# Expert stage head: one signal per cleared tail, held weight requests, splits behind relu and x halves

## The chip, the cores and the metric

One core of one Trainium2 chip. The metric is the time of one execution in device microseconds; the kernel before has a median of 712.32 us over three runs (707.57, 712.32, 713.63).

## The reference, cut to what matters

```python
x = attention(q, k, v)                      # 1536 tokens x 512, local window + block summaries
xn = x / (norm(x) + 1e-6); en = emb / (norm(emb) + 1e-6)
logits = xn @ en.T / tau
expert_idx = argmax(logits, axis=1)         # 8 experts, one for each token
gate = softmax(logits)[arange(N), expert_idx]
for e in range(8):                          # w1[e] 512x1024, w2[e] 1024x512
    rows = expert_idx == e
    y[rows] = gate[rows] * (relu(x[rows] @ w1[e]) @ w2[e])
h = y @ w_in                                # 512x2048
g = P(h) / Q(h)                             # a cubic over a quadratic in |h|
out = g @ w_out                             # 2048x512
```

## The kernel before, in words

All products are made from float32 values split into a high and a low half, three products (high x high, high x low, low x high) for each. ScalarE (ACT) casts the high half, VectorE (DVE) subtracts it from the source for the low half (helper `lo_of`, line 1240, so all low halves carry that line).

**Stages.** Attention over 12 tiles of 128 tokens runs to about 172 us of the span. Each finished tile of x is scattered by POOL to `x_by_slot` in HBM (`scatter`, line 648), one region for each expert. Behind the last token of each expert the region is cleared by an indirect DMA of zeros (`clear_tail`, line 652), because the expert stage reads whole tiles of 128 rows. Then comes the expert stage (19 tiles, `MAXT`), then the last network in 48 units (lines 1763 and 1778).

**A tile of the expert stage.** `tile_b(i)` on TensorE (PE) has this order: `g1(i+1, 0)` (12 matmuls, line 1705: first half of the hidden layer of the *next* tile), transposes of the hidden rows of tile i (line 1493), `g1(i+1, 1)` (12 matmuls), `x_transposes(i+2)` (4 transposes, line 1493), `g2(i)` (24 matmuls, line 1726). `g1` waits for both halves of w1 of its expert (`half_ready[0]`), `g2` for both of w2 (`half_ready[1]`). Head: `g1(0)` in both halves, hidden transposes, half of `g2(0)`, `x_transposes(1)`, the other half of `g2(0)`, `g1(1)`, `x_transposes(2)`, then the loop. The first tile is made in the program outside the loop (`first_tile`).

**Weights.** One expert is four chunks of 1 MB: 0 and 1 are w1 (`raw_early`), 2 and 3 are w2 (`raw_late`), with one buffer for each. `W` has two slots, for the expert at work and for the next. A chunk goes SP request, landing, ACT cast (`split_hi`, line 865), DVE low half (`split_lo`), and only then may SP request the next chunk into that buffer (`load_half`, line 483). SP issues in program order: of expert e+1 chunks 0 and 1, then of expert e chunks 2 and 3. Expert 0 is loaded and split by POOL during attention. If tile i+1 is the first of its expert (`If(new1)`), tile i splits chunks 0 and 1 of the expert after that one; if tile i is the first of its expert (`If(new)`), tile i splits chunks 2 and 3 of the next.

**Order on ACT in `tile_b(i)`:** high halves of the transposed hidden rows (`HT`, line 945), splits of chunks 0 and 1, `relu(i+1)` (line 876, one for each half of g1), `x_hi(i+2)` (line 870), splits of chunks 2 and 3, copy of the result to `yo` (line 973). **On DVE:** low halves of `HT`, small work in tiles 1 to 4 (`gates` and others), low halves of chunks 0 and 1, `x_lo(i+2)`, low halves of chunks 2 and 3.

**POOL at the head:** scatter of tile 11, tails 1 to 3 (all on one semaphore, `zeroed`), a wait for all scatters, a wait for the table of tiles, a wait for all three tails, `load_x(1)`, `load_x(2)` (rows of tiles 1 and 2, line 683), tails 4 to 7, `load_x(3)`, then the stores of y.

**SP at the head:** rows of tile 0 (line 478), a wait for the end of attention's products, chunks 0 and 1 of expert 1, waits for `bx_mm`, all scatters and all square sums, chunks 2 and 3 of expert 1, chunks 0 and 1 of expert 2, then the loop.

Of the kernel before, what the change touches and what calls it, by code (L numbers as in the profile page):

```python
# [34 lines left out]
AHEAD = 3  # L35
# [3 lines left out]
def moe_mlp_kernel(nc, q, k, v, emb, tau, w1, w2, w_in, w_out, a_coef, b_coef, out):  # L39
    B, H, S, D = q.shape  # L40
    E, DM, F = w1.shape
# [19 lines left out]
    MAXT = NT + E - 1  # L61
# [12 lines left out]
    with ctx:  # L74
        ctx.enter_context(nc.allow_low_precision("float32r halves carry float32 exactly"))

        def sem(name):
            return ctx.enter_context(nc.semaphore(name))
# [173 lines left out]
        PER = CHUNKS // 2  # L252
        pool_chain, dve_chain = sem("pool_chain"), sem("dve_chain")
        ident_ready, mask_ready, consts_ready, cleared = sem("ident_ready"), sem("mask_ready"), sem("consts_ready"), sem("cleared")
        zero_set, zeroed, zidx_ready = sem("zero_set"), sem("zeroed"), sem("zidx_ready")
        emb_square, emb_log, emb_root, en_ready = sem("emb_square"), sem("emb_log"), sem("emb_root"), sem("en_ready")
        eT_mm, eb_ready = sem("eT_mm"), sem("eb_ready")
        k_hi, k_lo, kt_mm, kt_act, kt_dve = sem("k_hi"), sem("k_lo"), sem("kt_mm"), sem("kt_act"), sem("kt_dve")
# [134 lines left out]
        def _(sp):  # L393
# [83 lines left out]
            sp.wait_ge(scattered, 16 * (NT - 2))  # L477
            sp.dma_start(xg[0], xs[0:P, :]).then_inc(x0_in, 16)
            sp.wait_ge(pv_mm, UNITS)
            def load_half(e, half):  # L480
                for c in range(half * PER, (half + 1) * PER):
                    sp.wait_ge(half_ready[half], (e - 1) * PER + c % PER + 1)
                    sp.dma_start(raw_tile(c, F if c < 2 else DM), expert_chunk(e, c)).then_inc(raw_in[c], 16)

# [2 lines left out]
                    sp.wait_ge(half_ready[half], (E - 1) * PER + c % PER + 1)  # L487
                    sp.dma_start(raw[c], win_v[:, c, :]).then_inc(raw_in[c], 16)

            load_half(1, 0)  # L490
            sp.wait_ge(bx_mm, 1)
            sp.wait_ge(scattered, 16 * NT)
            sp.wait_ge(ss_done, NT)
            load_half(1, 1)
            load_half(2, 0)
            with sp.Fori(2, E - 1) as e:
# [17 lines left out]
        def _(pool):  # L514
# [136 lines left out]
            def clear_tail(e, done):  # L651
                G_.indirect_dma_start(out=xs, out_offset=bass.IndirectOffsetOnAxis(ap=zidx[:, e:e + 1], axis=0),
                                      in_=VA[:, 0, :], in_offset=None).then_inc(done, 16)
# [18 lines left out]
            pool.wait_ge(zero_set, 1)  # L672
            pool.wait_ge(zidx_ready, 1)
            for e in range(1, AHEAD + 1):
                clear_tail(e, zeroed)
            pool.wait_ge(scattered, 16 * NT)
            pool.wait_ge(tab_ready, 1)

# [30 lines left out]
                                      in_=ost[:, T % CT, :], in_offset=None).then_inc(o_out[T % 2], 16)  # L709

            for i in range(1, AHEAD):
                pool.wait_ge(zeroed, 16 * AHEAD)
                load_x(i)
            for e in range(AHEAD + 1, E):
                clear_tail(e, zeroed)
            for i in range(MAXT):
                if i == 1:
                    pool.wait_ge(zeroed, 16 * (E - 1))
                if i + AHEAD < MAXT - 1:
                    load_x(i + AHEAD)  # L720
                if i == 0:
                    pool.wait_ge(crow_ready, 1)
                store_y(i)
                if i == MAXT - 5:
                    load_x(MAXT - 1)
                if i == FIRST_PLACED:
                    pool.wait_ge(gate_ready, 1)
                    pool.wait_ge(c_at_ready, 1)
                if FIRST_PLACED <= i < FIRST_PLACED + SORTED // 2:
                    place_gates(2 * (i - FIRST_PLACED))  # L730
                    place_gates(2 * (i - FIRST_PLACED) + 1)
                if i == FIRST_PLACED + SORTED // 2 + 1:
                    pool.wait_ge(gates_out, 16 * SORTED)
                    pool.dma_start(placed[:, :, :], gs.rearrange("(t p) c -> p t c", p=P)).then_inc(placed_in, 16)
                if i == MAXT - 5:
                    pool.wait_ge(token_ready, 1)
                    pool.wait_ge(y_out, 16 * (MAXT - 4))
                    for T in range(X2_SLOTS):
                        load_x2(T)
                if i == MAXT - 4:  # L740
                    load_x2(CT - 1)
# [13 lines left out]
        def _(act):  # L755
# [184 lines left out]
            def tile_b(i, here, after):  # L940
                new, e, other = here
                act.wait_ge(g2_mm, i + 1)
                for half in range(2):
                    act.wait_ge(ht_mm, i * 2 + half + 2)
                    A_.copy(HT[:, HI, half * BANK:(half + 1) * BANK], bank[2 + half][:, :]).then_inc(ht_hi, 1)  # L945
                if i == 2:
                    act.wait_ge(shifted, 1)
                    A_.activation(LG3[:, :, :], LG2[:, :, :], ACT.Exp).then_inc(exps_done, 1)
                if i < MAXT - 1:
                    new1, e1, other1 = after  # L950
                    with act.If(new1):
                        split_hi(e1, other1, 0)
                        split_hi(e1, other1, 1)
                if i < MAXT - 1:
                    relu(i + 1)
                if i + 2 < MAXT:
                    x_hi(i + 2)
                if i == MAXT - 2:
                    for tt in range(CT):
                        x2_hi(0, tt)  # L960
                with act.If(new):
                    split_hi(e, other, 2)
                    split_hi(e, other, 3)
                if i == MAXT - 2:
                    for j in range(4):
                        wout_hi(j)
                if i == MAXT - 1:
                    unit(0)
                    unit(1)
                act.wait_ge(g2_mm, i + 2)  # L970
                if i > 0:
                    act.wait_ge(y_out, i * 16)
                A_.copy(yo[:, :], bank[5][:, :]).then_inc(y_sb, 1)  # L973

            def first_tile(after):
                act.wait_ge(g2_mm, 1)
                for half in range(2):
                    act.wait_ge(ht_mm, half + 2)
                    A_.copy(HT[:, HI, half * BANK:(half + 1) * BANK], bank[2 + half][:, :]).then_inc(ht_hi, 1)
                split_hi(0, 1, 1)  # L980
                x_hi(1)
                new1, e1, other1 = after
                with act.If(new1):
                    split_hi(e1, other1, 0)
                    split_hi(e1, other1, 1)
                relu(1)
                x_hi(2)
                split_hi(0, 1, 2)
                split_hi(0, 1, 3)
                act.wait_ge(g2_mm, 2)  # L990
                A_.copy(yo[:, :], bank[5][:, :]).then_inc(y_sb, 1)
# [20 lines left out]
        def _(dve):  # L1012
# [401 lines left out]
            def tile_b(i, here, after):  # L1414
                new, e, other = here
                for half in range(2):
                    dve.wait_ge(ht_hi, i * 2 + half + 1)
                    cols = slice(half * BANK, (half + 1) * BANK)
                    lo_of(HT[:, LO, cols], bank[2 + half][:, :], HT[:, HI, cols]).then_inc(ht_lo, 1)
                if i == 1:  # L1420
                    gates()
                if i == 2:
                    gates2()
                if i == 3:
                    places()
                if i == 4:
                    early_places()
                if i < MAXT - 1:
                    new1, e1, other1 = after
                    with dve.If(new1):  # L1430
                        split_lo(e1, other1, 0)
                        split_lo(e1, other1, 1)
                if i + 2 < MAXT:
                    x_lo(i + 2)
                if i == MAXT - 2:
                    for tt in range(CT):
                        x2_lo(0, tt)
                with dve.If(new):
                    split_lo(e, other, 2)
                    split_lo(e, other, 3)  # L1440
                if i == MAXT - 3:
                    for T in range(CT):
                        gated(T)
                if i == MAXT - 2:
                    for j in range(4):
                        wout_lo(j)
                if i == MAXT - 1:
                    unit(0)
                    unit(1)

            def first_tile(after):
                for half in range(2):
                    dve.wait_ge(ht_hi, half + 1)
                    cols = slice(half * BANK, (half + 1) * BANK)
                    lo_of(HT[:, LO, cols], bank[2 + half][:, :], HT[:, HI, cols]).then_inc(ht_lo, 1)
                split_lo(0, 1, 1)
                x_lo(1)
                counts()
                rows_in_order()
                new1, e1, other1 = after  # L1460
                with dve.If(new1):
                    split_lo(e1, other1, 0)
                    split_lo(e1, other1, 1)
                x_lo(2)
                split_lo(0, 1, 2)
                split_lo(0, 1, 3)

# [389 lines left out]
```

## Time and profile before

| | |
|---|---|
| runs | 707.57, 712.32, 713.63 us; median 712.32 |
| profiled execution | 706.86 us, its span 705.4 us |
| PE busy | 671.7 us, 95% of the span |
| DVE, ACT, POOL busy | 490.1, 410.2, 160.7 us |
| head of the expert stage | about 176 to 220 us of the span |
| tiles 2 to 8 | about 220 to 303 us |
| last network | about 424 us to the end |

Times within the text are microseconds from the start of the span of the profiled execution. A row of the timeline gives the start, the duration, the engine, the line, the operation, output and inputs, the number of instructions merged, and in brackets the idle time before it with what ended it. An engine's idle time matters only where it lies on the chain of work that ended last.

### The profile page before, as it was taken

How to read it: one execution, taken by the hardware profiler on the slowest of the kernel's cores; microseconds unless marked ns; L12 is line 12 of the kernel's file. 1: busy time of each engine (PE TensorE's matmuls, PEld its weight loads, DVE VectorE, ACT ScalarE, POOL GpSimd, SP SyncE). 2: the span in 40 equal slices, each digit the busy share in tenths (PEclk: the TensorE clock that was granted, in tenths of full speed). 3: DMA queues.
4: the chain of work that ended last, by engine and by line, in shares of the span. 5: the costliest groups of instructions: out<-in, count | busy, mean ns of one | idle time of the engine just before them, and what ended most of it. 6: DMA issues, size and time to landing. Idle time of an engine off the chain costs nothing.

```text
span 705.4 us, 11254 instructions
## 1 busy us (share of the span) xinstructions
PE 671.7 (95%) x3326; PEld 535.4 (76%) x3326; DVE 490.1 (69%) x980; ACT 410.2 (58%) x774; POOL 160.7 (23%) x213
## 2 busy tenths in 40 slices
PE   4788999999689999999999999999999999999997
PEld 4566777776568887788888888888888888888885
DVE  7565676667567686323313447999989899898886
ACT  6464656655356675444324546876666666676664
POOL 3349899613500011230101201100111000020000
PEclk9999999999989999999999999999999999999999
DMA  8599989534873999228504610100011000010001
GB/s 290 120 327 215 216 223 211 141 93 135 335 268 144 348 337 349 73 44 284 180 31 141 216 33 32 45 1 30 16 31 45 1 16 0 1 60 1 1 0 59
DMA packets 57730, 89.80 MB, mean 127 GB/s; under 512 B 32304, under 2 KB 32320, under 8 KB 56392
## 3 DMA queue, kind: packets, MB, share of 16 engines
q1 hardware_dynamic: 49704, 64.91, 29.9%
q0 software_dynamic: 7520, 24.15, 10.5%
q8 instruction: 30, 0.49, 0.3%
q14 instruction: 28, 0.23, 0.1%
q10 hardware_dynamic: 448, 0.02, 0.0%
HBM read 63.50 MB, written 16.63 MB: 114 GB/s over the span
## 4 chain that ended last, share of the span: by engine, by line
PE 77%; DMA 10%; ACT 4%; DVE 4%; POOL 2%; SPq 1%; issue 1%; DVEq 0%; ACTq 0%; POOLq 0%
PE bank L1763 19%; PE bank L1778 18%; PE bank L1726 10%; PE bank L1705 10%; PE bank L1493 8%; DMA raw_late<-in_moe_w_dram 4%; PE bank L1602 4%; PE bank L1576 3%; PE bank L1601 3%; ACT weights L865 2%; DMA raw_early<-in_moe_w_dram 2%; DVE weights L1240 2%; DMA kraw<-in_k_dram 2%; PE bank L1619 2%; DMA qraw<-in_q_dram 1%
## 5 line engine op out<-in xcount | busy, mean ns | idle before, releaser
L1763 PE MATMUL bank<-X2T,weights 128*128 128x512 f32 x576 | 143.1, 397 | 0.0
L1778 PE MATMUL bank<-weights,G 128*128 128x512 f32 x576 | 139.4, 391 | 1.8 <-DVE G L1240 1.8
L1778 PEld LDWEIGHTS bank<-weights,G 128*128 128x128 f32 x576 | 108.0, 188 | 26.4 <-DVE G L1240 2.6
L1763 PEld LDWEIGHTS bank<-X2T,weights 128*128 128x128 f32 x576 | 107.7, 188 | 24.9
L1726 PE MATMUL bank<-weights,HT 128*128 (+1 forms) x456 | 112.7, 402 | 2.4 <-DVE HT L1240 2.4
L1705 PE MATMUL bank<-weights,XT 128*128 (+1 forms) x432 | 109.8, 404 | 3.3 <-DVE XT L1240 3.2
L1726 PEld LDWEIGHTS bank<-weights,HT 128*128 128x128 f32 x456 | 85.2, 190 | 22.4 <-issue 3.1
L1705 PEld LDWEIGHTS bank<-weights,XT 128*128 128x128 f32 x432 | 80.4, 190 | 22.8 <-issue 3.7
L917 ACT ACTIVATE qd<-bank,coef 128x512 f32<-128x512 f32 x48 | 33.0, 688 | 75.9 <-PE bank L1763 75.7
L813 ACT ACTIVATE es<-es,nmx 128x182 f32<-128x182 f32 x96 | 42.5, 444 | 49.3 <-DVE nmx L1112 48.3
L1240 DVE TENSOR_TENSOR HT<-bank,HT 128x512 fp32r<-128x512 f32 x38 | 24.4, 684 | 66.6 <-ACT HT L945 49.5
L690 POOL DMA_DIRECT2D y_in_order<-yo x19 | 10.6, 559 | 193.5 <-ACT yo L973 179.2
L1240 DVE TENSOR_TENSOR weights<-raw_late,weights 128x2048 f32 (+2 forms) x20 | 41.3, 2076 | 17.7 <-ACT weights L865 17.7
L1384 DVE SCALAR_TENSOR_TENSOR qd<-sq,absb,qd 128x512 f32<-128x512 f32 x48 | 36.1, 751 | 23.1 <-ACT sq L918 23.1
L1112 DVE CUSTOM_DVE_ANT_0 es<-bank,mask 128x182 f32<-128x182 f32 x96 | 31.3, 339 | 27.3 <-PE bank L1576 26.8
L1240 DVE TENSOR_TENSOR weights<-raw_early,weights 128x2048 f32 (+2 forms) x20 | 40.9, 2076 | 11.7 <-ACT weights L865 8.8
L945 ACT CAST HT<-bank 128x512 fp32r<-128x512 f32 x36 | 19.3, 590 | 36.9 <-PE bank L1493 36.9
L865 ACT CAST weights<-raw_late 128x2048 f32 (+1 forms) x16 | 30.4, 1913 | 14.9 <-DMA raw_late<-in_moe_w_dram 14.9
L925 ACT ACTIVATE pb<-bank,ncoef 128x512 f32<-128x512 f32 x48 | 37.8, 787 | 0.0
L1401 DVE SCALAR_TENSOR_TENSOR pb<-pb,ncoef,rr 128x512 f32<-128x512 f32 x48 | 36.1, 752 | 1.7
L1394 DVE SCALAR_TENSOR_TENSOR pb<-pb,ncoef,bank 128x512 f32<-128x512 f32 x48 | 35.9, 747 | 1.7
L927 ACT ACTIVATE rr<-qd,onep 128x512 f32<-128x512 f32 x48 | 34.7, 723 | 1.5 <-DVE qd L1384 1.5
(244 smaller groups left out, 1121.9 us busy)
## 6 DMA issues: line engine op xcount, KB each, us to landing
raw_early<-in_moe_w_dram SPq DMA_DIRECT2D x14, 1024.0 KB
raw_late<-in_moe_w_dram SPq DMA_DIRECT2D x14, 1024.0 KB
KWs<-KW SPq DMA_DIRECT2D x48, 182.0 KB, 3.5
y_in_order<-yo POOLq DMA_DIRECT2D x19, 256.0 KB
xg<-x_by_slot POOLq DMA_DIRECT2D x18, 256.0 KB, 6.1
x_all<-in_moe_w_dram POOLq DMA_DIRECT2D x8, 512.0 KB, 5.7
x_by_slot<-x_all SPq DMA_DIRECT2D x1, 3328.0 KB, 14.4
kraw<-in_k_dram SPq DMA_DIRECT2D x3, 1024.0 KB, 8.3
```

The lines of the kernel that those rows point to most:

```text
L813: A_.activation(e_, e_, ACT.Exp, bias=nmx[:, slot:slot + 1], scale=-1.0, accum_out=sums[:, T % 2, 2 * p + i:2 * p + i + 1]).then_inc(exp_d ...
L865: A_.copy(W[:, bass.ds(other, 1), HI, c * CH:(c + 1) * CH].rearrange("p s n -> p (s n)"), raw[c]).then_inc(half_hi[c // PER], 1)
L925: A_.activation(pb[s], h, ACT.Identity, bias=ncoef[:, 2:3], scale=ncoef[:, 3:4]).then_inc(lin_done, 1)
L1240: return V.tensor_tensor(out_, src, hi.bitcast(F32), ALU.subtract)
L1384: V.scalar_tensor_tensor(q_, h2, absb[:, 1:2], q_, ALU.mult, ALU.add).then_inc(q_done, 1)
L1394: V.scalar_tensor_tensor(g_, g_, ncoef[:, 1:2], h, ALU.add, ALU.mult).then_inc(h_read, 1)
L1401: V.scalar_tensor_tensor(g_, g_, ncoef[:, 0:1], r_, ALU.add, ALU.mult).then_inc(g_sb, 1)
L1493: return T_.transpose(dst, src, ident[0:rows, 0:rows])
L1705: last = T_.matmul(bank[half][:, :], x_t(i)[:, xa, kc * P:(kc + 1) * P], weights(par, wa, kc * F + half * BANK), start=(kc == 0 and n_ == ...
L1726: last = T_.matmul(bank[5][:, :], HT[:, ha, fc * P:(fc + 1) * P], weights(par, wa, KC * F + fc * DM), start=(fc == 0 and n_ == 0), stop=(f ...
L1763: last = T_.matmul(bank[6 + f % 2][:, :], W[:, 0, wa, kc * F2 + f * P:kc * F2 + (f + 1) * P], X2T[c % 2][:, xa, kc * C_TOK:(kc + 1) * C_TO ...
L1778: last = T_.matmul(bank[tt][:, :], G[:, f % 2, ga, tt * P:(tt + 1) * P], W[:, 1, wa, f * DM:(f + 1) * DM], start=(f == 0 and n_ == 0), sto ...
```

## The change

- `zeroed_of[0..2]`: tails 1, 2 and 3 signal a semaphore each; `load_x(1)` waits for tail 1, `load_x(2)` for tail 2, `load_x(3)` for tail 3; the wait for tails 4 to 7 counts those alone.
- SP requests chunk 0 of expert 1 as before, chunk 1 only after `bx_mm` (the x rows of tile 0 are transposed), and chunks 2 and 3 of expert 1 and all that follows only once the rows of tile 1 have landed (`xg_in[1]`).
- ACT: `relu(i+1)` and `x_hi(i+2)` come ahead of the splits of chunks 0 and 1, in `first_tile` and in every `tile_b`. DVE: `x_lo(i+2)` comes ahead of the low halves of chunks 0 and 1.

```diff
--- before.py
+++ after.py
@@ -253,6 +253,7 @@
         pool_chain, dve_chain = sem("pool_chain"), sem("dve_chain")
         ident_ready, mask_ready, consts_ready, cleared = sem("ident_ready"), sem("mask_ready"), sem("consts_ready"), sem("cleared")
         zero_set, zeroed, zidx_ready = sem("zero_set"), sem("zeroed"), sem("zidx_ready")
+        zeroed_of = [sem(f"zeroed_of{e}") for e in range(1, AHEAD + 1)]
         emb_square, emb_log, emb_root, en_ready = sem("emb_square"), sem("emb_log"), sem("emb_root"), sem("en_ready")
         eT_mm, eb_ready = sem("eT_mm"), sem("eb_ready")
         k_hi, k_lo, kt_mm, kt_act, kt_dve = sem("k_hi"), sem("k_lo"), sem("kt_mm"), sem("kt_act"), sem("kt_dve")
@@ -477,8 +478,8 @@
             sp.wait_ge(scattered, 16 * (NT - 2))
             sp.dma_start(xg[0], xs[0:P, :]).then_inc(x0_in, 16)
             sp.wait_ge(pv_mm, UNITS)
-            def load_half(e, half):
-                for c in range(half * PER, (half + 1) * PER):
+            def load_half(e, half, first=0):
+                for c in range(half * PER + first, (half + 1) * PER):
                     sp.wait_ge(half_ready[half], (e - 1) * PER + c % PER + 1)
                     sp.dma_start(raw_tile(c, F if c < 2 else DM), expert_chunk(e, c)).then_inc(raw_in[c], 16)
 
@@ -487,10 +488,12 @@
                     sp.wait_ge(half_ready[half], (E - 1) * PER + c % PER + 1)
                     sp.dma_start(raw[c], win_v[:, c, :]).then_inc(raw_in[c], 16)
 
-            load_half(1, 0)
+            sp.dma_start(raw_tile(0, F), expert_chunk(1, 0)).then_inc(raw_in[0], 16)
             sp.wait_ge(bx_mm, 1)
+            load_half(1, 0, 1)
             sp.wait_ge(scattered, 16 * NT)
             sp.wait_ge(ss_done, NT)
+            sp.wait_ge(xg_in[1], 16)
             load_half(1, 1)
             load_half(2, 0)
             with sp.Fori(2, E - 1) as e:
@@ -672,7 +675,7 @@
             pool.wait_ge(zero_set, 1)
             pool.wait_ge(zidx_ready, 1)
             for e in range(1, AHEAD + 1):
-                clear_tail(e, zeroed)
+                clear_tail(e, zeroed_of[e - 1])
             pool.wait_ge(scattered, 16 * NT)
             pool.wait_ge(tab_ready, 1)
 
@@ -709,13 +712,15 @@
                                       in_=ost[:, T % CT, :], in_offset=None).then_inc(o_out[T % 2], 16)
 
             for i in range(1, AHEAD):
-                pool.wait_ge(zeroed, 16 * AHEAD)
+                pool.wait_ge(zeroed_of[i - 1], 16)
                 load_x(i)
             for e in range(AHEAD + 1, E):
                 clear_tail(e, zeroed)
             for i in range(MAXT):
+                if i == 0:
+                    pool.wait_ge(zeroed_of[AHEAD - 1], 16)
                 if i == 1:
-                    pool.wait_ge(zeroed, 16 * (E - 1))
+                    pool.wait_ge(zeroed, 16 * (E - 1 - AHEAD))
                 if i + AHEAD < MAXT - 1:
                     load_x(i + AHEAD)
                 if i == 0:
@@ -947,14 +952,14 @@
                     act.wait_ge(shifted, 1)
                     A_.activation(LG3[:, :, :], LG2[:, :, :], ACT.Exp).then_inc(exps_done, 1)
                 if i < MAXT - 1:
+                    relu(i + 1)
+                if i + 2 < MAXT:
+                    x_hi(i + 2)
+                if i < MAXT - 1:
                     new1, e1, other1 = after
                     with act.If(new1):
                         split_hi(e1, other1, 0)
                         split_hi(e1, other1, 1)
-                if i < MAXT - 1:
-                    relu(i + 1)
-                if i + 2 < MAXT:
-                    x_hi(i + 2)
                 if i == MAXT - 2:
                     for tt in range(CT):
                         x2_hi(0, tt)
@@ -979,12 +984,12 @@
                     A_.copy(HT[:, HI, half * BANK:(half + 1) * BANK], bank[2 + half][:, :]).then_inc(ht_hi, 1)
                 split_hi(0, 1, 1)
                 x_hi(1)
+                relu(1)
+                x_hi(2)
                 new1, e1, other1 = after
                 with act.If(new1):
                     split_hi(e1, other1, 0)
                     split_hi(e1, other1, 1)
-                relu(1)
-                x_hi(2)
                 split_hi(0, 1, 2)
                 split_hi(0, 1, 3)
                 act.wait_ge(g2_mm, 2)
@@ -1425,13 +1430,13 @@
                     places()
                 if i == 4:
                     early_places()
+                if i + 2 < MAXT:
+                    x_lo(i + 2)
                 if i < MAXT - 1:
                     new1, e1, other1 = after
                     with dve.If(new1):
                         split_lo(e1, other1, 0)
                         split_lo(e1, other1, 1)
-                if i + 2 < MAXT:
-                    x_lo(i + 2)
                 if i == MAXT - 2:
                     for tt in range(CT):
                         x2_lo(0, tt)
@@ -1457,11 +1462,11 @@
                 x_lo(1)
                 counts()
                 rows_in_order()
+                x_lo(2)
                 new1, e1, other1 = after
                 with dve.If(new1):
                     split_lo(e1, other1, 0)
                     split_lo(e1, other1, 1)
-                x_lo(2)
                 split_lo(0, 1, 2)
                 split_lo(0, 1, 3)
```

## Rows read from the trace of the kernel before

**Rows 1.** The page, chain of work that ended last, by engine
```profile
PE 77%; DMA 10%; ACT 4%; DVE 4%; POOL 2%; SPq 1%; issue 1%; DVEq 0%; ACTq 0%; POOLq 0%
```

**Rows 2.** The chain in order of time: start us, us, what
```profile
188.74 11.34 DMA raw_early<-in_moe_w_dram
```

**Rows 3.** Timeline of PE, expert stage (columns as told above)
```profile
185.06 3.03 PE L1726 MATMUL bank<-weights,HT 128*128 128x512 f32 x12 [1.10 <-DVE HT L1240]
191.67 0.66 PE L1493 MATMUL bank<-ident,xg 128*128 128x128 f32 x4 [3.58 <-DMA xg<-x_by_slot]
192.08 4.59 PE L1726 MATMUL bank<-weights,HT 128*128 128x512 f32 x12
...
205.36 4.36 PE L1705 MATMUL bank<-weights,XT 128*128 x12 [2.66 <-DVE XT L1240]
...
213.85 5.85 PE L1726 MATMUL bank<-weights,HT 128*128 x24
...
244.61 3.07 PE L1705 MATMUL bank<-weights,XT 128*128 x12
...
277.99 5.86 PE L1726 MATMUL bank<-weights,HT 128*128 x24 [0.75 <-DVE HT L1240]
```

**Rows 4.** Timeline of POOL: tails 1 and 3, rows of tile 1
```profile
175.40 0.97 POOL L652 DMA_INDIRECT x_by_slot<-VA,zidx  x1 [0.30 <-issue]
...
177.99 0.97 POOL L652 DMA_INDIRECT x_by_slot<-VA,zidx  x1 [0.30 <-issue]
184.68 0.58 POOL L683 DMA_DIRECT2D xg<-x_by_slot  x1 [5.72 <-issue]
```

**Rows 5.** Landing from issue: tile 0's rows (168.69), tail 1, tail 3, tile 1's rows
```profile
DMA to landing us min/median/max: 2.7/2.7/2.7
...
DMA to landing us min/median/max: 5.3/5.3/5.3
...
DMA to landing us min/median/max: 5.1/5.1/5.1
...
DMA to landing us min/median/max: 7.0/7.0/7.0
```

**Rows 6.** SP's timeline: the first requests behind all scatters
```profile
181.29 0.92 SPq L483 DMA_DIRECT2D raw_late<-in_moe_w_dram  x2
```

**Rows 7.** A stretch: PE, PEld, DVE, ACT, POOL busy, granted clock, DMA share, GB/s
```profile
58.00:60.00 2.00, 2.00 (x12) 1.41 (x12) 0.47 (x4) 0.54 (x2) 1.59 (x7) 1.00 0.97 224
```

**Rows 8.** Stretches, PE alone: us, busy, granted clock, DMA share, GB/s
```profile
193.50:194.00 0.50, 0.50 (x3) 0.50 1.06 434
...
208.00:208.50 0.50, 0.50 (x3) 0.50 1.01 418
```

**Rows 9.** Timeline of PE, attention: a gap behind which the clock stayed
```profile
57.99 0.32 PE L1576 MATMUL bank<-KW,QS 128*128 128x182 f32 x1 [2.11 <-DMA KWs<-KW]
```

**Rows 10.** Timeline of ACT: head, then tiles 2, 3, 8 and 15
```profile
200.18 1.91 ACT L865 CAST weights<-raw_early 128x2048 f32 x1 [2.56 <-DMA raw_early<-in_moe_w_dram]
...
223.03 1.08 ACT L945 CAST HT<-bank 128x512 fp32r<-128x512 f32 x2 [2.58 <-PE bank L1493]
...
235.54 1.07 ACT L945 CAST HT<-bank 128x512 fp32r<-128x512 f32 x2 [2.71 <-PE bank L1493]
...
300.53 1.07 ACT L945 CAST HT<-bank 128x512 fp32r<-128x512 f32 x2 [2.71 <-PE bank L1493]
...
388.22 1.07 ACT L945 CAST HT<-bank 128x512 fp32r<-128x512 f32 x2 [2.71 <-PE bank L1493]
...
392.37 3.72 ACT L865 CAST weights<-raw_late 128x2048 f32 x2
```

**Rows 11.** Timeline of DVE: head, then tile 3
```profile
205.37 4.49 DVE L1240 TENSOR_TENSOR weights<-raw_late,weights 128x2048 fp32r<-128x2048 f32 x2 [0.22 <-ACT weights L865]
211.14 1.29 DVE L1240 TENSOR_TENSOR HT<-bank,HT 128x512 fp32r<-128x512 f32 x2 [1.27 <-ACT HT L945]
...
239.31 4.49 DVE L1240 TENSOR_TENSOR weights<-raw_early,weights 128x2048 f32 x2 [0.37 <-DVE gate_id L1317]
```

## The prediction

> **What bounds the kernel now.** I read the page's chain first: 77% of the span is PE and 10% DMA [rows 1], so a change is worth what it moves on PE, and the DMA share says where PE is held. In order of time, the DMA pieces lie in the expert stage; the one of the head is chunk 1 of expert 2, requested at 188.74 and landed 11.34 later, at 200.08 [rows 2]. Then PE's timeline: in the head it waits 1.10, 3.58 and 2.66 us [rows 3], for low halves, for the rows of tile 1, and for the x halves of tile 2. Behind the second and third wait the granted clock lies at the lower level, 1.2 GHz: 0.50 at 193.5 and at 208.0 [rows 8]. From 205.36 PE goes on almost without a gap to the end, so what the head saves stays saved unless tiles 2 to 8 give it back. Those I read by ACT's HT rows: tile 2 at 223.03, tile 3 at 235.54 (a tile without a stall: 12.51), tile 8 at 300.53 [rows 10]. Six tiles took 77.5 where 6 x 12.51 is 75.1: 2.4 us are lost there, 0.75 of it in the gap at 277.99 [rows 3], where low halves stand behind weight chunks that landed late.
>
> **Head, the rows of tile 1.** Tail 1 lands at 175.40 + 5.3 = 180.7, tail 3 at 177.99 + 5.1 = 183.1 [rows 4, 5]. The load goes out at 184.68 [rows 4], 1.6 behind tail 3 (register load and issue). With a signal for each tail the last of its waits is for the scatter of tile 11; SP, which waits for the same, is released at 181.29 [rows 6]. So the load goes at 181.3 + 1.6 = 182.9, 1.8 earlier: the separate signals are worth no more than that. Its flight was 7.0 with weights requested just ahead of it, while tile 0's rows took 2.7 [rows 5]. These are the two bounds. I take 2.7: weights are held, and chunk 1, now requested at about 175.3, is through by then (1.05 MB of it and as much of scatter and tails, at the 418 GB/s of [rows 8], is 5.0 us). The rows land at 185.6 (189.9 by the other bound). The Trainium skill, page DMA: Bandwidth & Descriptors, Queues, rings and completion order, says that each DMA engine goes round-robin between its queues packet by packet. By that rule 0.26 MB on POOL's queue beside SP's would get half the rate and need some 1.3 us, an estimate, where 0.6 would do alone; the hold would then be worth under 1 us. The trace doesn't agree, 7.0 against 2.7, so the sum goes by the rows.
>
> PE's first half of g2(0) starts at 185.06 as before (nothing in front of it moves) and takes 2.8, so the transposes of tile 1 start at 187.9 instead of 191.67: 3.8 gained. The second half takes 4.59 now behind the lower clock, 3.03 in the first half [rows 3]: 1.56 gained. g1(1) then runs to about 196.8, transposes of tile 2 to 197.2, then relu, x_hi and x_lo (0.6 and 0.7) no longer have splits ahead of them, and g1(2, 0) starts at about 198.8 against 205.36. The lead is 6.5 us here, and the wait in front is 1.6 instead of 2.66.
>
> **What is late next: w2 of expert 1.** g2(1) needs the low halves of chunks 2 and 3 of expert 1, and DVE has chunks 0 and 1 of expert 2 ahead of them in its program. Those can't start before x_lo(2), and chunk 1 lands late: held requests start at 185.6 instead of 181.29. From 187 on there remain 4 x 1.05 MB, 1.05 of tails 4 to 7 and some 0.4 of x rows, 5.6 MB at 418 GB/s: 13.4 us, with the completion about 200.7; before it was 200.08. Then a cast of 1.91 [rows 10], 0.2 of hand-over, three low halves at 2.25 (4.49 for two) and half of the HT pair of 1.29 [rows 11]: 200.7 + 1.9 + 0.2 + 6.75 + 0.65 = 210.2, against g2(1) at 213.85 [rows 3]. PE is ready at 198.8 + 2.8 + 0.9 + 2.8 + 0.4 = 205.7 and waits 4.5, more than the 3.58 behind which the clock fell. So once more 1.56 is lost. **Head: 213.85 - 210.2 - 1.6 = 2.0 us gained.** Bounds: 4.2 gained if chunk 1 is in when ACT is free (209.7) and the clock stays; with the 7.0 flight everything held lands 4.3 later and the head gives 2.0 - 4.3, 2.3 lost.
>
> **Loop, the moved splits.** In `tile_b(i)` ACT now waits for g1(i+1, 1) and the transposes of tile i+2 before the splits. Where the splits start then is seen in tile 15, where late chunks already stand behind x_hi: 392.37 - 388.22 = 4.15 behind the HT start [rows 10], not 1.0. First cast done at 4.15 + 1.91, hand-over 0.2, two low halves 4.49: ready 10.75 behind HT. PE wants them, where tiles i+1 and i+2 both are first of an expert, at 244.61 - 235.54 = 9.07 [rows 3, 10]; now they are ready at 239.31 + 4.49 = 243.8 [rows 11], 0.8 ahead of need, so the cover is thin and the move breaks it. Stall 1.7. By the splits in ACT's timeline, tiles 1, 3, 4, 5, 6, 10 and 15 are first of an expert; the pairs are (3,4), (4,5), (5,6): **three stalls, 5.0 us**. Bounds: nothing if the stall replaces gaps that tiles 3 to 7 have anyway beyond the 2.4, and 5.0 + 3 x 1.56 = 9.7 if each wait lowers the clock. I take it unlowered: behind a wait of 2.11 [rows 9] the next stretch is at 1.00 [rows 7]. In exchange the tiles stretch to 14.2, four chunks and 0.5 MB of rows need 11.3 at 418 GB/s, so the chunks are in when wanted and the **2.4 lost before go**. Chunks 2 and 3 end at 10.75 + 4.5 = 15.25; g2 wants HT low halves 12.51 + 3.35 behind: 0.65 spare after them at most, no stall and no reserve.
>
> **Edits at nothing:** three semaphores and the POOL waits for tails 2 and 3 (landed by 183.1, with the load of tile 1 and its issue ahead of them; without that cover 1 us at tile 2's rows); the wait for tails 4 to 7 (POOL waits for y anyway until 208). Queued behind SP's new wait are chunks 2 and 3, then all later requests, priced above. Later tiles keep a spare: no other pair of firsts, and PE waits for neither relu nor x_hi there.
>
> **Sum.** -2.0 + 5.0 - 2.4 = +0.6 us, a span of 706.0 and 707.5 for the profiled execution's 706.86. That execution is 5.5 under the median and the four known times mean 710.1; between both I place before at 711.2 and forecast 711.8. What can be told from no change is about 1%, 7 us.
>
> **Rivals.**
> - *The splits stay hidden* (14%). Were the low halves ready by 9.07, or were the stalls to lie in gaps that are there, 5.0 falls away: -4.4, and -6.5 with the clock up and chunk 1 early at the head. For it: waits in tiles 5 to 7 exist [rows 3]. Against: 0.8 of spare for 2.4 of delay. 705 to 707.
> - *The clock falls at the three waits* (13%), the other side: each 1.6 to 1.7 us wait in front of g1(4,0), g1(5,0), g1(6,0) is followed by a stretch at 1.2 GHz, 1.56 each as in [rows 3]: +0.6 + 4.7 = +5.3, 716.5; with the waits at 2.3 or more (chunks landing late) it passes 1%, +7. Decides: whether a wait under 2.11 can lower it; 2.66 did, 2.11 and 1.10 didn't. The Trainium skill, page TensorE: Matmul & The Clock Gate, What's actually happening, says that the gate's window is free-running, so that the place of a gap counts too. By that rule one in three falling would give +2.2; the trace shows only that 2.11 was safe once.
> - *The hold starves the head* (15%): tile 1's rows take 7.0 all the same and the four chunks come 4.3 later: +4.9, 716.
> - *The hold and signals do nothing* (8%): rows of tile 1 still land at 190 or later by something I don't see, with the weights on time; the head gains 0, the loop costs 2.6: 714.
> - My sum within 2 us: 50%.
>
> **The numbers.** 711.8; own range 706 to 717 by the runs' spread. With the rivals 704 to 719. Faster by over 1% needs 7 us, which only the first rival nears: 0.11 with the runs' scatter. Slower by over 1%: the second and third at their ends, or together, 0.19. Within 1%: 0.70.
>
> **What would show it.** Right: rows of tile 1 in flight under 4 us; no PE gap before their transposes and clock 1.00 there; a gap of 4 to 5 before g2(1) behind DVE's HT, with 0.5 clock after it; three gaps of about 1.7 in front of g1 at tiles 4, 5, 6, ended by DVE weights; none before g2(6). Wrong: no such three gaps, or the train of four chunks landing well past 201.

## The result: slower by 1.7%, and where the trace has it

The changed kernel takes 724.52 us (median of 6 runs), the kernel before 710.97 in the same six comparisons; the ratio is 1.0166, 95% interval 1.0102 to 1.0231, some 11.8 us. The medians lie 13.6 us apart; the ratio is smaller because it compares the means of the fast runs, and the changed kernel's slowest run, 729.55 us, is not one of them. Forecast was 711.8, in a range of 704 to 719, with 0.19 for slower by over 1%.

The profiled executions differ by more, 723.9 against 705.4. Of these 18.5 us, 5.1 lie ahead of anything that was changed: g1(0) starts at 181.75, not 176.69. Over the fourteen kernels profiled in this study that start lies between 176.7 and 182.8, and between 176.7 and 180.9 in the five that have no edit anywhere ahead of it. So all stages are measured from the start of g1(0). "HT cast of tile 2" is the start of ACT's cast of tile 2's hidden rows behind it, "tiles 2 to 8" the time from that cast to the one of tile 8:

| | g1(0) starts | HT cast of tile 2 | tiles 2 to 8 | tile 8 to end |
|---|---|---|---|---|
| before | 176.7 | +46.3 | 77.5 | 404.9 |
| after | 181.8 | +51.5 | 84.8 | 405.9 |

The head lost 5.2 where 2.0 were to be gained, the loop 7.3 where 2.6 were to be lost, and 1.0 came behind tile 8, where nothing was forecast. PE's timeline of the changed kernel, in the places of [rows 3]:

```profile
190.29 3.03 PE L1731 MATMUL bank<-weights,HT 128*128 128x512 f32 x12 [1.27 <-DVE HT L1245]
193.58 0.65 PE L1498 MATMUL bank<-ident,xg 128*128 128x128 f32 x4 [0.26 <-DMA xg<-x_by_slot]
193.99 3.05 PE L1731 MATMUL bank<-weights,HT 128*128 128x512 f32 x12
...
204.68 3.06 PE L1710 MATMUL bank<-weights,XT 128*128 x12 [1.60 <-issue]
...
222.36 7.54 PE L1731 MATMUL bank<-weights,HT 128*128 x24 [10.50 <-DVE HT L1245]
...
244.13 3.06 PE L1710 MATMUL bank<-weights,XT 128*128 x12 [1.71 <-DVE weights L1245]
...
258.62 3.06 PE L1710 MATMUL bank<-weights,XT 128*128 x12 [1.70 <-DVE weights L1245]
...
273.48 4.61 PE L1710 MATMUL bank<-weights,XT 128*128 x12 [2.08 <-DVE weights L1245]
...
308.82 5.87 PE L1731 MATMUL bank<-weights,HT 128*128 x24 [1.40 <-DVE HT L1245]
```

The wait for tile 1's rows is gone (0.26, was 3.58), and g1(2,0) starts 22.9 behind g1(0), not 28.7: 5.7 us ahead. Then g2(1) waits 10.5 us and all of that and more is gone. Behind it stand the three gaps in front of g1 of tiles 4, 5 and 6. The chain of waits says what the 10.5 are made of (start, us, what):

```profile
180.46 8.51 DMA x_by_slot<-VA,zidx
...
190.58 2.96 DMA xg<-x_by_slot
...
195.25 17.37 DMA raw_early<-in_moe_w_dram
...
212.73 1.91 ACT weights L870
```

Tail 1 flies 8.5 us (5.3 in [rows 5]), so the rows are asked for 8.8 behind g1(0), later than before (8.0). They fly 3.0 instead of 7.0. Then the held weights set out, and chunk 1 of expert 2 is 17.4 us on its way. Behind its cast DVE still has three low halves to make, its own and the two of expert 1's w2, before the HT low halves that g2(1) wants:

```profile
214.80 2.29 DVE L1245 TENSOR_TENSOR weights<-raw_early,weights 128x2048 f32 x1 [1.24 <-ACT weights L870]
217.01 4.49 DVE L1245 TENSOR_TENSOR weights<-raw_late,weights 128x2048 fp32r<-128x2048 f32 x2
221.41 1.28 DVE L1245 TENSOR_TENSOR HT<-bank,HT 128x512 fp32r<-128x512 f32 x2
```

SP's timeline has the request that was at 181.29 [rows 6], 4.6 behind g1(0), at 11.9 behind it; ACT's has the casts of chunks 0 and 1 of expert 2, the second at 31.0 behind g1(0), 23.5 before [rows 10]:

```profile
193.69 0.95 SPq L484 DMA_DIRECT2D raw_late<-in_moe_w_dram  x2
```

```profile
209.16 1.91 ACT L870 CAST weights<-raw_early 128x2048 f32 x1 [5.41 <-DMA raw_early<-in_moe_w_dram]
212.73 1.90 ACT L870 CAST weights<-raw_early 128x2048 f32 x1 [1.66 <-DMA raw_early<-in_moe_w_dram]
```

### The profile page after: what moved, and what is told of

Same layout as the page of the kernel before. It is cut to its first block, busy times and chain, and to the rows that moved or that the text cites. A ratio compares the mean times of both kernels' runs of the same rounds, so it can differ in the third digit from the quotient of the medians.

```text
span 723.9 us, 11255 instructions
## 1 busy us (share of the span) xinstructions
PE 679.1 (94%) x3326; PEld 540.1 (75%) x3326; DVE 490.2 (68%) x980; ACT 410.5 (57%) x774; POOL 161.4 (22%) x213
## 4 chain that ended last, share of the span: by engine, by line
PE 76%; DMA 10%; DVE 5%; ACT 4%; issue 3%; SPq 1%; DVEq 1%; POOL 0%; POOLq 0%; ACTq 0%
PE bank L1768 19%; PE bank L1783 17%; PE bank L1731 9%; PE bank L1710 9%; PE bank L1498 9%; PE bank L1607 4%; PE bank L1581 4%; DMA raw_early<-in_moe_w_dram 3%; PE bank L1606 3%; DMA raw_late<-in_moe_w_dram 3%; DVE weights L1245 3%; ACT weights L870 2%; DMA kraw<-in_k_dram 2%; PE bank L1624 2%; PE bank L1514 1%
## 5 line engine op out<-in xcount | busy, mean ns | idle before, releaser
L693 POOL DMA_DIRECT2D y_in_order<-yo x19 | 10.6, 559 | 205.1 <-ACT yo L978 184.8
L881 ACT ACTIVATE hr<-bank 128x512 f32<-128x512 f32 x38 | 22.8, 606 | 34.3 <-PE bank L1710 34.3
```

## The experiments

Two theories at first. **S**: the order of the splits costs most, in the loop. **R**: the held requests do, by making weights late from the head on. The changed kernel is exactly the sum of four parts: tail signals, held requests, new order in the first tile, new order in the loop. Results, with the stages in us from the same marks as above and the ratio to the kernel before with its 95% interval:

| run | ratio | HT tile 2 | tiles 2 to 8 | 8 to end |
|---|---|---|---|---|
| before | 1 | 46.3 | 77.5 | 404.9 |
| 1. order only, both places | 1.0135 (1.0068-1.0203) | 49.6 | 84.1 | 407.3 |
| 2. signals and holds only | 1.0054 (1.0022-1.0087) | 53.4 | 77.4 | 404.8 |
| 3. signals only | 1.0003 (0.9966-1.0039) | 46.9 | 77.3 | 404.8 |
| 4. changed, loop order undone | 1.0035 (0.9995-1.0076) | 48.1 | 76.4 | 404.9 |
| 5. loop order only | 1.0114 (1.0041-1.0187) | 44.6 | 84.1 | 407.2 |
| 6. as 4, chunk 1 not held | 1.0004 (0.9965-1.0042) | 47.7 | 77.2 | 404.8 |
| 7. signals, w2 first | 1.0114 (1.0071-1.0156) | 45.8 | 79.3 | 406.0 |
| 8. as 7, transposes later | 1.0013 (0.9986-1.0041) | 45.3 | 78.8 | 404.8 |
| 9. as 8, and SP's order | 0.9914 (0.9885-0.9943) | 40.2 | 77.7 | 404.8 |
| 10. loop order except in tiles 2-4 | 1.0061 (1.0028-1.0095) | 47.2 | 78.6 | 406.1 |
| 11. first tile's order only | 1.0043 (1.0009-1.0077) | 44.9 | 76.8 | 404.8 |
| 12. as 9, first tile's order undone | 1.0022 (0.9991-1.0053) | 45.2 | 80.6 | 406.0 |

**1. Order only**, on ACT and DVE, first tile and loop (written short):

```diff
-    (splits of chunks 0, 1)      # ACT; DVE alike
     relu(i + 1)
     x_hi(i + 2)
+    (splits of chunks 0, 1)
```

> The kernel before with only the new order on ACT and DVE (relu and x halves ahead of the splits of chunks 0 and 1, in the first tile and in the loop); requests and tail signals as before. Theory S (the splits cost it): tiles 2 to 8 take 84 to 85 us between their HT casts instead of 77.5, with PE gaps of 1.7 to 2.1 in front of g1 of tiles 4, 5, 6; the head (start of g1(0) to g1 of tile 3) costs 1 to 3 us more, because the low halves of w2 of expert 1 now end near 215 on the scale of before and not 209.9. In all +8 to +10 us. Theory R (the held requests cost it): the loop takes 78 to 80 and the head is even; in all under +3.

Measured 49.6 to tile 2 (46.3 before), 84.1 for tiles 2 to 8, the three gaps at 1.65, 1.70, 2.08, and g1 of tile 3 at 45.7. S holds, in size too.

**2. Tail signals and held requests only.**

> The kernel before with only the tail signals and the held requests; order of splits as before. Theory S: tiles 2 to 8 take 77.5 +- 1 us; the head costs 5 to 8, because chunk 1 of expert 2 lands some 31 us behind the start of g1(0) (23.4 before) and relu(1), x_hi(2) stand behind its split: g1(2,0) starts 35 to 36 behind g1(0) instead of 28.7. In all +5 to +8. Theory R (requests cost nearly all of it): the loop slows as well, to 82 or more, and the total is +11 or more.

The loop took 77.4: the held requests do not slow it, and R is refuted. In the head g1(2,0) waited for x halves that stood behind a split of late weights:

```profile
212.66 5.49 PE L1710 MATMUL bank<-weights,XT 128*128 x12 [12.10 <-DVE XT L1245]
```

It started 34.7 behind g1(0), 7.1 lost at tile 2. The timed runs show 3.8 us, less than this one trace and less than the 5 to 8 expected. Part of the 7.1 is the clock's, and not a wait for weights: in this trace the first half of g2(0) ran at the lower clock behind a gap of 1.46, where it takes 3.03 before.

```profile
186.70 4.58 PE L1731 MATMUL bank<-weights,HT 128*128 128x512 f32 x12 [1.46 <-DVE HT L1245]
```

**3. Tail signals only.**

> The kernel before with only a signal for each of tails 1 to 3. Rows of tile 1 are asked for 0.5 to 1.8 us earlier (8.0 us behind the start of g1(0) before) and still fly 6 to 7 us, as the weights go out at the same time; chunk 1 of expert 2 still lands about 23.4 behind g1(0) and sets g1(2,0). Both theories: total within 2 us of before; a gain over 4 us would say that the signal was the valuable part.

As expected: rows asked for 6.6 behind g1(0), and in flight for 7.9 us. Signals alone are worth nothing that the runs can tell (0.9966 to 1.0039).

**4. The changed kernel with the loop's order put back.**

> The changed kernel with the loop's order of ACT and DVE put back (first tile's order, tail signals and held requests kept). Theory S: three gaps in front of g1 of tiles 4 to 6 are gone, tiles 2 to 8 take 77.5 +- 1.5 us instead of 84.8, the head stays 5 us longer than before (g1 of tile 3 starts 48 behind g1(0), 42.9 before); in all +4 to +6 over before. Theory R: the loop stays at 82 or more, since the late requests of the head keep the weights late; +10 or more.

The loop's loss is gone with its order (76.4). The head lost 1.8 in this trace, less than the 5 expected: tail 1 flew 5.2 here and the weights were asked for 8.5 behind g1(0). In the profiles of this run, of 9, 11 and 12, SP's request for tile 0's rows stands 9 us ahead of g1(0), 8 in the others, so one trace of the head is not all of it. How far apart traces of one head lie, three kernels show whose head nobody edited: before, 5 and 10 have tile 2 at 46.3, 44.6 and 47.2. The 1.8 lost here is no more than that spread; by the ratio the head costs 2.5 us (0.9995 to 1.0076), less than the 4 to 6 expected.

**5. The loop's order alone.**

> The kernel before with only the loop's order changed on ACT and DVE (relu and x halves ahead of splits of chunks 0 and 1 in every tile of the loop); first tile, requests and signals as before. Theory S: tiles 2 to 8 (HT cast of tile 2 to that of tile 8) 83 to 85 us instead of 77.5, gaps of 1.7, 1.7, 2.1 in front of g1 of tiles 4, 5, 6 ended by DVE's weights and the lower clock behind the third; head as before (g1 of tile 3 at 42.9 +- 1 behind g1(0)); total +5.5 to +7.5. Rival: the loop's loss in the earlier runs came from weights that the head had made late; then here 77.5 to 80.

This is the cleanest of the loop. PE's timeline:

```profile
233.04 3.07 PE L1705 MATMUL bank<-weights,XT 128*128 x12 [1.70 <-DVE weights L1240]
...
247.53 3.06 PE L1705 MATMUL bank<-weights,XT 128*128 x12 [1.70 <-DVE weights L1240]
...
262.39 4.61 PE L1705 MATMUL bank<-weights,XT 128*128 x12 [2.08 <-DVE weights L1240]
...
297.03 5.86 PE L1726 MATMUL bank<-weights,HT 128*128 x24 [0.69 <-DVE HT L1240]
...
348.04 5.86 PE L1726 MATMUL bank<-weights,HT 128*128 x24 [0.65 <-DVE HT L1240]
...
705.71 4.62 PE L1778 MATMUL bank<-weights,G 128*128 128x512 f32 x12 [1.84 <-DVE G L1240]
```

Without any hold, 84.1 for tiles 2 to 8 and 8.1 us in all by the ratio, where 5.5 to 7.5 were expected. The 2.3 us behind tile 8 are the gap of 0.65 in tile 11 and the last twelve matmuls, 4.62 instead of 3.06.

**6. As 4, with chunk 1 requested beside chunk 0 as before**, the rest held; the loop's order is the old one. The lines that differ from the changed kernel's requests:

```diff
-sp.dma_start(raw_tile(0, F), expert_chunk(1, 0))
+load_half(1, 0)
 sp.wait_ge(bx_mm, 1)
-load_half(1, 0, 1)
```

> Tail signals, first tile's new order and the hold of all requests behind tile 1's rows, but chunk 1 of expert 1 requested together with chunk 0 as before. If chunk 1 beside the tails is what slows them: tail 1 in flight 5 to 6.3 us (8.5 and 8.0 in the two runs with chunk 1 held), tile 1's rows asked for 6.6 behind g1(0) (8.8 in the changed kernel) and landed by 10, chunk 1 of expert 2 lands at about 28.5 instead of 30.9, g1 of tile 3 at 45 to 46 instead of 48.0. Rival (flights vary by themselves): tail 1 above 7 us here too, g1 of tile 3 at 47 or later. Total +2 to +4 over before by the first.

Tail 1 flew 6.4, rows were asked for 6.8 behind g1(0) and flew 3.0; chunk 1's cast at 27.1, g1 of tile 3 at 44.2. By the ratio the kernel is as fast as before (1.0004, 0.9965 to 1.0042), not 2 to 4 us slower as expected. Tail 1's flight over these kernels:

| chunk 1 | tail 1 in flight, us |
|---|---|
| with chunk 0 (before, 1, 3, 6) | 5.3, 5.2, 6.3, 6.4 |
| held until `bx_mm` (after, 2, 4) | 8.5, 8.0, 5.2 |

In 4, tails 2 and 3 flew 8.1 and 7.4, so there too the chunk reached them, one tail later. Tail 2 tells the two groups apart without exception: 7.9, 7.3 and 8.1 with chunk 1 held, 3.8 to 5.9 in all eleven kernels that request it with chunk 0. Tail 1 is at 3.9 to 6.6 in those eleven.

**7. Expert 1's w2 first**, with the tail signals, no holds, loop as before; ACT's first tile, written short (DVE alike):

```diff
 x_hi(1)
+split_hi(0, 1, 2)
+split_hi(0, 1, 3)
 relu(1)
 x_hi(2)
 (splits of chunks 0, 1 of expert 2)
-split_hi(0, 1, 2)
-split_hi(0, 1, 3)
```

> Tail signals, no holds, loop as before; in the first tile relu(1) and the x halves of tile 2 ahead of the splits of expert 2's chunks, and expert 1's chunks 2 and 3 (w2, wanted first) ahead of both. If the head is set by what DVE has in front of tile 1's HT low halves: g1(2,0) at 27.5 behind g1(0) (28.7 before), g2(1) at 34 to 35 (37.2 before) with no wait above 1 us, g1 of tile 3 at 40 to 41 instead of 42.9; total -2 to -3. Rival: chunks 2 and 3 come later than 20 behind g1(0), relu(1) stands behind them and the head is no shorter than before.

g2(1) came at 31.9 with no gap in front of it, better than expected, and g1 of tile 3 at 37.6. And then g2(2) waited 4.1 and the clock fell: all was given back one tile on, and the total is 1.1% slower, where 2 to 3 us were to be gained. The forecast of the head was right as far as it went; it did not look one tile further. The whole 8.1 us of the ratio isn't explained by that: from g1(0) on this trace is only 2.4 us longer than before, and 1.3 of them are the last twelve matmuls. What the four timed runs have beyond it stays open.

**8. The same, PE's transposes of tile 1 behind all of g2(0).**

```diff
-g2(0, 0, 0, (0, FC // 2))
-x_transposes(1)
-g2(0, 0, 0, (FC // 2, FC))
+g2(0, 0, 0)
+x_transposes(1)
```

> As the one with expert 1's w2 first, and PE's transposes of tile 1 moved behind all of g2(0) instead of between its halves, so that PE works while tile 1's rows fly. g2(0) in one piece from 8.4 to 14, a wait of 1 to 3 us, g1(1) at 17 (19.8 before), g2(1) at 31.5 to 33 and g1 of tile 3 at 37 to 39 instead of 42.9; total -4 to -6. Rival: chunk 1 of expert 2 (23.4 behind g1(0)) and DVE's four low halves set g2(1) anyway: at 34.5 as without the move, total -2 to -3.

g2(1) at 31.2, then the same wait in g2(2), and a total as before (1.0013) where 4 to 6 us were to be gained. The timed runs have 7 and 8 1.0% apart, some 7 us; their traces have 2.2 from g1(0) to the end, so the rest of that difference has no cause shown. In 8 PE's and SP's timelines show the wait and its cause:

```profile
227.57 8.37 PE L1729 MATMUL bank<-weights,HT 128*128 x24 [4.24 <-DVE HT L1243]
```

```profile
187.05 22.65 SPq L484 DMA_DIRECT2D raw_early<-in_moe_w_dram  x4
210.00 1.01 SPq L484 DMA_DIRECT2D raw_late<-in_moe_w_dram  x2
```

Chunks 2 and 3 of expert 2 were asked for at 210.00, 30.6 behind g1(0), because SP's program has expert 3's chunks 0 and 1 ahead of them; their buffers were free at 201.8.

**9. And SP's order.** Expert 2's chunks 2 and 3 ahead of expert 3's chunks 0 and 1:

```diff
 load_half(2, 0)
-with sp.Fori(2, E - 1) as e:
+load_half(2, 1)
+load_half(3, 0)
+with sp.Fori(3, E - 1) as e:
```

> As the run with expert 1's w2 first and the transposes of tile 1 behind g2(0), plus SP's program order: chunks 2 and 3 of expert 2 requested ahead of chunks 0 and 1 of expert 3 (they were requested 30.6 behind g1(0), though their buffers were free at 20.3 and 22.6, and g2(2) waited 4.2 for the low halves behind them). Expected: they land by 30 to 32, are split in tile 1 at once, no wait above 1 us in front of g2(2); g2(1) at 31.2, HT cast of tile 2 at 40.3 and of tile 3 at 52.8 to 54 (59.9 there, 58.8 before); total -4 to -6 us, ratio 0.992 to 0.995. Rival: expert 3's chunks 0 and 1, now behind them, land late for tile 2's splits and g1(4,0) waits 3 us or more; total -1 to -2.

```profile
197.28 5.85 PE L1710 MATMUL bank<-weights,XT_second 128*128 x24 [1.60 <-DVE XT_second L1245]
205.17 3.06 PE L1710 MATMUL bank<-weights,XT 128*128 x12 [1.60 <-issue]
255.85 3.07 PE L1710 MATMUL bank<-weights,XT 128*128 x12 [0.19 <-issue]
277.22 5.86 PE L1731 MATMUL bank<-weights,HT 128*128 x24 [1.65 <-DVE HT L1245]
```

These are its PE gaps of over 0.1 us from g1(1) on, but for the last one, which all kernels have. Tile 2 at 40.2, the loop at 77.7, and 0.9914 (0.9885 to 0.9943): 704.81 us, 6.1 us faster than the kernel before by the ratio. It beats both kernels.

**10. The loop's new order everywhere except in tiles 2, 3 and 4.**

> The kernel before with the loop's new order in all tiles but 2, 3 and 4 (the three in which tiles i+1 and i+2 both are the first of their expert). Theory S: the whole loss of the loop sits in these three; with them put back tiles 2 to 8 take 77 to 78.5 us again (84.1 with the new order in all), no PE gap ended by DVE's weights; total within 2 us of before. Rival: the new order costs in each tile with splits (tiles 5, 9, 14 too): 80 or more, +2 to +3 in all.

The gaps ended by DVE's weights are gone, and 5.5 of the 6.6 us of tiles 2 to 8. But the ratio says 4.3 us still (2.0 to 6.7), so S was right on the three gaps and wrong that they are the whole: g2(7) waited 1.86 (0.56 before) and g2(11) 1.06, both for HT low halves. What is left moved are the splits of tiles 5, 9 and 14, and with them SP's later requests; that these are the way was not tried by itself.

**11. The first tile's order alone.**

> The kernel before with only the first tile's new order on ACT and DVE. g1(2,0) starts 27.5 to 28.5 behind g1(0) (28.7 before) at full clock, but g2(1) waits some 4 us for the low halves of expert 1's chunks 2 and 3, which now begin only behind x_lo(2): g2(1) at 38.5 (37.2 before) and at the lower clock, g1 of tile 3 at 45.7 (42.9 before). Tiles 2 to 8 77.5. Total +2 to +3.5. If instead g1 of tile 3 stands at 42.9 or less, the head loss of the order-only run was the clock's chance.

The total, 3.1 us by the ratio, is as expected; the trace isn't: g1 of tile 3 stands at 41.5, because in it tile 1's rows came 12.3 behind g1(0) instead of 15.0. By the expectation's own test, 42.9 or less, the loss that run 1's head had would be the clock's chance; it isn't that alone. What doesn't depend on the rows is g2(1): it waited 3.64 and ran at the lower clock, as in run 1 (3.76), where before it doesn't wait:

```profile
215.16 7.41 PE L1726 MATMUL bank<-weights,HT 128*128 x24 [3.64 <-DVE HT L1240]
```

**12. Run 9 with the first tile's order undone.**

> The fastest kernel so far (w2 of expert 1 first, transposes of tile 1 behind g2(0), SP requests expert 2's chunks 2 and 3 ahead of expert 3's chunks 0 and 1, tail signals) with the one thing undone that it shares with the changed kernel's order: in the first tile relu(1) and x_hi(2), x_lo(2) stand behind the splits of expert 2's chunks 0 and 1 again. If the order of the first tile is right as such: relu(1) waits for the split of chunk 1, which lands 22 to 23.5 behind g1(0), so g1(2,0) starts at 27.5 to 28.5 instead of 24.1 and the HT cast of tile 2 at 44 to 45 instead of 40.2; total 3 to 4.5 us slower than that kernel, ratio to before 0.996 to 1.0. Rival: the gain came from the w2 and request order alone: HT cast of tile 2 by 41.5, ratio 0.991 to 0.993.

```profile
208.68 4.55 PE L1710 MATMUL bank<-weights,XT 128*128 x12 [5.12 <-DVE XT L1245]
...
283.56 7.42 PE L1731 MATMUL bank<-weights,HT 128*128 x24 [3.09 <-DVE HT L1245]
```

g1(2,0) at 27.6, tile 2 at 45.2, ratio 1.0022: 7.7 us slower than run 9 by the two ratios, more than expected, since tiles 2 to 8 lost 2.9 as well (the gap of 3.09 and the clock behind it). The first tile's order is a good one, once w2 is out of its way. Both profiles have tile 0's rows requested 9 us ahead of g1(0), so they can be compared.

## Why the prediction was wrong, step by step

The mechanisms were forecast in their places, and their sizes were wrong: +0.6 us was the sum, -2.0 for the head and +2.6 for the loop. By the timed runs the head costs 2.5 (run 4) and the loop's order 8.1 (run 5), so both terms missed, by 4.5 and 5.5 (both ratios have wide intervals). The head's term failed at the train of held weights, the loop's at the 2.4 that were to be gained, the clock, and what came behind tile 8.

**Held rows of tile 1: right in flight, wrong in departure.** 3.0 in flight where 2.7 was taken. The request was to go 1.8 earlier; it went 0.8 later. I had counted chunk 1's bytes beside tails and scatter and found room for them by 180.3 (175.3 + 5.0), but took tail 1's landing as unmoved at 5.3. It flew 8.5, 8.0 and 5.2 with chunk 1 beside it.

**Train of held weights: the term that sank the head.** I had 5.6 MB at the rate of a saturated stretch, 13.4 us. From the first request to the cast of expert 2's chunk 1 the traces have 18.9 before, and 19.0, 18.1, 18.4, 17.2 in the changed kernel and runs 2, 4, 6. The time on the way nearly stays, so a hold of 7.3 (4.6 to 11.9) moved the end by 7.5 (23.5 to 31.0); in runs 2, 4 and 6 holds of 6.8, 3.9 and 5.3 moved it by 6.0, 3.5 and 3.6. The row for it stood in front of me: 181.29 [rows 6] to the cast at 200.18 [rows 10]. The sum used a rate where it had a duration. That both come to 19 is a measurement, no rule: before, chunk 1 of expert 2 was requested 7.5 behind the first of the train, once its buffer was free, and flew 11.3; in the changed kernel it was requested 1.6 behind and flew 17.4. The bytes were right: 5.7 MB moved between 193.69 and 212.73, a mean of 299 GB/s. The changed kernel's stretches show where the rate doesn't hold (columns as in [rows 7]). The train starts at 0.40 busy, with the last tails in flight the DMA engines are 0.80 busy for 153 GB/s, and from 210.5 on, 2.1 us ahead of the last landing, little moves.

```profile
194.00:196.00 2.00, 2.00 (x12) 1.64 (x10) 1.04 (x4) 0.59 (x1) 1.67 (x2) 1.00 0.40 147
...
198.00:200.00 2.00, 2.00 (x10) 1.59 (x10) 0.00 (x0) 0.06 (x1) 1.11 (x2) 1.00 0.80 153
200.00:202.00 2.00, 2.00 (x10) 1.60 (x9) 0.00 (x0) 0.54 (x1) 0.00 (x0) 1.00 1.02 410
```

**What is late next: right, and larger.** DVE's HT low halves behind w2 of expert 1 held g2(1), as forecast, by 10.5 us, not 4.5. Chunk 1's cast came at 31.0 where 24.0 was reckoned; the rest of the chain (casts, three low halves, HT) was 9.6, as the 9.5 forecast. With the clock behind it, 7.54 instead of 5.85, as forecast, that makes the head +5.2 in this trace. The third rival had the hold starving the head, but through the rows' flight; what came was the tail's flight and the length of the train.

**Loop, three stalls: right in place and number, a little short in size.** Forecast 1.7 each. From the start of g2 to the next g1 it is 5.68 us without a wait (281.96 to 287.64 in the changed kernel) and 7.55, 7.55 and 7.93 here: 1.87, 1.87 and 2.25, in all 6.0, not 5.0. (The prediction sets a delay of 2.4 against 0.8 of cover; by its own rows, 6.26 against 3.77 for the start of the low halves, the delay is 2.5, and its stall of 1.7 follows from that.) In tile 4 DVE started the low halves 0.6 behind the cast, not 0.2.

**"The 2.4 lost before go": wrong.** Of the 84.8, less six tiles at 12.51, less 6.0 and the 1.55 below, 2.2 are left, of 2.4 before: 1.40 in front of g2(7) in the changed kernel, 0.69 in run 5 (0.56 before), so a gap of this kind stays. Stretching tiles 3 to 5 gave the DMA time, as reckoned, but also put off the requests: SP asks for chunks 2 and 3 only behind chunks 0 and 1, and these are now freed later. No run tried that step by itself.

**The clock: a rival that came true at one of three.** The forecast took no fall, on one safe gap of 2.11. The gap of 2.08 at 273.48 is followed by twelve matmuls in 4.61 instead of 3.06, in runs 1 and 5 too (4.39 and 4.61); the gaps of 1.7 aren't. That is 1.55 more. Loop: 6.0 + 1.55 - 0.2 = 7.3.

**Behind tile 8: at nothing in the forecast.** Here it is 1.0 us, 2.3 in run 5: a gap of 0.81 or 0.65 in tile 11, and in run 5 the lower clock at the last twelve matmuls, which 4 of the 14 profiles have.

**Point from which slower decided.** No one rival gave 11.8. Loop order alone gives 8.1 by the ratio, the other three parts together 2.5, and their sum of 10.6 is the result within the intervals. My "same" rested on a gain in the head that should have paid for the loop. That gain hung on the length of one train.

**What stays open.** Whether holding chunk 1 costs time by itself: runs 4 and 6 differ by 0.31%, with intervals that overlap. How much of the head's loss is in the common run: traces give +5.2 and +1.8 for the changed kernel's head (the second in run 4) and +7.1 for run 2, the timed runs 2.5 and 3.8. And what makes run 7 slower than its trace.

## What to carry to other kernels

Before work is moved ahead of a split or a cast, count forward on the slower engine to the next thing that waits behind it: 0.8 us of cover does not carry a delay of 2.5. A request that is held moved its landing by 0.7 to 1.0 of the hold here; price a train by its own measured duration, not by bytes over the peak rate, and check when its last request goes out. And when an early wait is cleared and the next tile gives it back, look at the requester's program order: here the same ACT and DVE order of the first tile was 0.4% slower alone and worth 7.7 us once w2's splits and requests stood where the consumer wants them.

## What the runs showed of the hardware

- **A gap of under 2 us can lower TensorE's clock, and need not.** The wait in front of the last twelve matmuls is 1.82 to 1.86 in all these kernels; they take 4.62, 4.59, 4.33 and 4.27 us in four of them and 3.01 to 3.06 in the others ([rows 9] have a gap of 2.11 with the clock up behind it). In run 2 even the gap of 1.46 in front of g2(0) is followed by 4.58 us for twelve matmuls, where gaps of 1.01 to 1.31 there are followed by 3.03 to 3.04. In run 5 the granted clock falls to 0.50, the level of 1.2 GHz, within the stretch (us, PE busy, granted clock, DMA share, GB/s):

```profile
705.00:707.00 2.00, 1.29 (x4) 0.86 0.00 0
707.00:709.00 2.00, 2.00 (x6) 0.50 0.29 116
```

  The Trainium skill, page TensorE: Matmul & The Clock Gate, What's actually happening, has the gate's window free-running, so that the place of a gap counts and not its length alone. The traces agree so far as gaps of one length go both ways; what decides the place, none of them shows. The same twelve matmuls differ by 1.2 to 1.6 us by it, and a short gap must be priced with a chance of it.
- **1 MB of reads into SBUF beside small writes to HBM lengthens the writes' completion**: tail 1's 0.26 MB took 8.5 and 8.0 us instead of 3.9 to 6.6, tail 2's 7.3 to 8.1 instead of 3.8 to 5.9. The Trainium skill, page DMA: Bandwidth & Descriptors, Queues, rings and completion order, says, of DMAs issued from SP and ACT, that the semaphore increment lands only behind every earlier write of that DMA engine, across its queues. The flights would fit that if it holds for POOL's tails too; no run here shows it against plain sharing.
